# Running the last two tiles of a three-matrix layer as a Strassen scheme of seven products

## The edit

Tiles 3 and 4 (the last two of 512 tokens) are no longer run by groups. They form one two-by-two product by Strassen's scheme: two halves of the 512 inputs, pairs of 128-output blocks, the two tiles. There are nine steps (a matrix and a pair of output blocks each) of seven products, each product 6 matmuls of 512 columns. For each step a 512 KB slice of the weights is loaded once more, four weight sums are made on VectorE, ScalarE makes the high parts and GpSimd the low parts. Four token sums are made once. Seven PSUM results go out by three copies (ScalarE), three additions and, from the second matrix on, maxima (VectorE). The attention of tiles 2, 3 and 4 (12 pairs) is placed beside the 36 groups of tiles 1 and 2, ending 5.5 groups before their end; the values of tiles 3 and 4 go to a raw float32 buffer instead of the split one. w_out's two parts are made in six pieces on ScalarE and GpSimd during the steps.

```diff
+PLAIN = 3
+S_TILE = MOST
+S_FROM = TOK * FIRST_PIECE[PLAIN]
+S_STEPS = GROUPS // 2
...
-SPREAD = {1: (3.1, 0.92), 2: (3.84, 1.35), 3: (3.93, 2.3), 4: (0.41, 2.66)}
-LEAD = {1: 2, 2: 1, 3: 2, 4: 2}
-LAG = {1: (1.26, 0.62), 2: (2.06, 0.98), 3: (3.84, 1.26), 4: (2.9, 1.73)}
+SPREAD = (3.1, 0.92)
+REST = (2.5, 5.5)
+LEAD = {1: 2, 2: 2, 3: 2, 4: 2}
+LAG = {1: (1.26, 0.62), 2: (1.85, 0.9), 3: (1.85, 0.9), 4: (1.85, 0.9)}
...
+END = LAYER1_AT[PLAIN]
+AHEAD = {
+    "SP": {"s_in0": END - 11.9, "s_in1": END - 5.9},
+    "ACT": {"s_hi0": END - 10.5, "s_hi1": END - 2.4, "xs_hi0": END - 11.2, "xs_hi1": END - 5.05, "xs_hi6": END - 4.4,
+            "xs_hi2": END - 4.2, "xs_hi3": END - 3.4, "xs_hi4": END - 3.3, "xs_hi5": END - 3.2},
+    "DVE": {"s_sum0": END - 10.6, "s_sum1": END - 4.3, "t_of0": END - 5.1, "t_of1": END - 5.0, "t_of2": END - 4.9,
+            "xs_lo0": END - 11.0, "t_of3": END - 4.2, "xs_lo3": END - 2.9, "xs_lo5": END - 2.3},
+    "POOL": {"s_lo0": END - 10.4, "xs_lo1": END - 4.9, "xs_lo2": END - 4.0, "xs_lo4": END - 3.1, "xs_lo6": END - 3.0,
+             "s_lo1": END - 2.2},
+}
...
+    if a == 1:
+        first, last = SPREAD
+        return first + (GROUPS * GROUP[0] - last - first) * u / (PAIRS - 1)
+    first, last = LAYER1_AT[1] + REST[0], LAYER1_AT[PLAIN] - REST[1]
+    return first + (last - first) * (n - 2 * PAIRS) / (ALL_PAIRS - 2 * PAIRS - 1)
...
+    s_banks = [(wide[i][:, 0:S_TILE], wide[i][:, S_TILE:2 * S_TILE], p_ps[i][:, 0:S_TILE]) for i in range(2)]
...
+        elif kind == "s_in":
+            n, pair = s_weight(i)
+            if i < 2:
+                eng.wait_ge(l1_done, GROUPS * (PLAIN - 1) + C1 * (i + 1))
+            else:
+                eng.wait_ge(s_lo, 4 * (i - 1))
+            eng.dma_start(s_raw[i % 2][:, :, :], w_dram[n][:, :, 2 * P * pair:2 * P * (pair + 1)]).then_inc(s_in[i % 2], 16)
...
-        sp.wait_ge(x_lo, ALL_PAIRS)
+        load(sp, "s_in", 2)
+        for m in range(PRODUCTS):
+            sp.wait_ge(xs_lo[m], 1)
         sp.dma_start(stage[:, 0:C1 * DM].rearrange("p (c n) -> p c n", c=C1),
                      w_out.rearrange("(c p) n -> p c n", p=P)).then_inc(wo1_in, 16)
-        sp.wait_ge(wo1_lo, 1)
+        for step in range(3, S_STEPS):
+            load(sp, "s_in", step)
+        sp.wait_ge(wo1_lo, C1)
...
+        def s_product(g, m):
+            a, c, d = s_banks[g % 2]
+            if m == 0:
+                pe.wait_ge(s_lo, 4 * (g + 1))
+                if g < 2:
+                    pe.wait_ge(maxed, NB * ALL_STEPS)
+                    pe.wait_ge(p_copied, ALL_STEPS)
+                    pe.wait_ge(x_hi, ALL_PAIRS)
+                else:
+                    pe.wait_ge(s_added, 3 * (g - 1))
+                    pe.wait_ge(*s_last(g - 2))
+            elif m == 2:
+                pe.wait_ge(s_copied, 3 * g + 1)
+            elif m == 4:
+                pe.wait_ge(s_copied, 3 * g + 2)
+            elif m == 5:
+                pe.wait_ge(s_copied, 3 * g + 3)
+            elif m == 6:
+                pe.wait_ge(s_added, 3 * g + 2)
+            if g == 0:
+                pe.wait_ge(xs_lo[m], 1)
+            bank = (a, c, a, d, a, d, a)[m]
+            for kc in range(2):
+                for x, (wp, xp) in enumerate(PASSES):
+                    mm = pe.matmul(bank, s_w[g % 2][:, wp, W_OF[m], kc, :], xs[:, m, xp, kc, :],
+                                   start=(m in (0, 1, 3) and kc == x == 0), stop=(kc == 1 and x == 2),
+                                   skip_group_check=True)
+            mm.then_inc(s_made, 1)
+
+        for g_at in range(S_STEPS):
+            for m in range(PRODUCTS):
+                s_product(g_at, m)
...
+        def s_hi_part(g, part):
+            to, raw = s_w[g % 2], s_raw[g % 2]
+            if part == 0:
+                act.wait_ge(s_in[g % 2], 16 * (g // 2 + 1))
+                after(act, s_made, PRODUCTS * (g - 1))
+                hi(to[:, 0, A11:A12 + 1, :, :].rearrange("p a k n -> p (a k) n"), raw[:, :, 0:P]).then_inc(s_hi, 1)
+            elif part == 1:
+                hi(to[:, 0, A22, :, :], raw[:, 2:4, P:2 * P]).then_inc(s_hi, 1)
+            else:
+                act.wait_ge(s_sum_of, 4 * (g + 1))
+                hi(to[:, 0, S1:S4 + 1, :, :].rearrange("p a k n -> p (a k n)"), s_add[g % 2][:, :, :, :].rearrange("p a k n -> p (a k n)"))\
+                    .then_inc(s_hi, 1)
+
+        def xs_hi_of(m):
+            if m == 0:
+                act.wait_ge(l1_done, GROUPS * (PLAIN - 1))
+                act.wait_ge(x_hi, PAIRS * PLAIN + 2)
+            else:
+                act.wait_ge(valued, ALL_PAIRS)
+                act.wait_ge(x_hi, ALL_PAIRS)
+            if m in (2, 3, 4, 5):
+                act.wait_ge(xt_sum, (2, 3, 1, 4)[m - 2])
+            hi(xs[:, m, 0, :, :], xs_from(m)).then_inc(xs_hi, 1)
+
+        def s_copy(g, n):
+
+            act.wait_ge(s_made, PRODUCTS * g + (1, 3, 4)[n])
+            if g > 0:
+                act.wait_ge(*s_done(g - 1, (0, 2, 1)[n]))
+            a, _, d = s_banks[g % 2]
+            act.activation(s_part[:, n, :], (a, a, d)[n], ACT.Copy).then_inc(s_copied, 1)
+
+        def s_last_out(g):
+            act.wait_ge(s_made, PRODUCTS * (g + 1))
+            act.activation(s_out(g, 0, 1), s_banks[g % 2][0], ACT.Copy).then_inc(s_last_act, 1)
+
+        def wo1_part(c):
+            act.wait_ge(wo1_in, 16)
+            hi(wo1[:, 0, c, :], stage[:, c * DM:(c + 1) * DM]).then_inc(wo1_hi, 1)
...
+        for g_at in range(S_STEPS):
+            if g_at > 0 and s_first(g_at - 1):
+                s_last_out(g_at - 1)
+            after_this = g_at + 1 if 2 <= g_at + 1 < S_STEPS else None
+            if after_this is not None:
+                s_hi_part(after_this, 0)
+            s_copy(g_at, 0)
+            if after_this is not None:
+                s_hi_part(after_this, 1)
+                s_hi_part(after_this, 2)
+            if g_at == S_STEPS - 1:
+                h1_parts(0)
+            s_copy(g_at, 1)
+            s_copy(g_at, 2)
+            if 2 <= g_at < 2 + C1:
+                wo1_part(g_at - 2)
+        act.wait_ge(*s_done(S_STEPS - 1, 2))
+        act.wait_ge(*s_last(S_STEPS - 1))
+        act.wait_ge(s_made, PRODUCTS * S_STEPS)
...
+        def part_sums(g):
+            dve.wait_ge(s_in[g % 2], 16 * (g // 2 + 1))
+            after(dve, s_lo, 4 * (g - 1))
+            raw = s_raw[g % 2]
+            a11, a12, a21, a22 = (raw[:, 2 * k:2 * k + 2, f * P:(f + 1) * P] for f in range(2) for k in range(2))
+            s1, s2, s3, s4 = (s_add[g % 2][:, i, :, :] for i in range(4))
+            dve.tensor_tensor(s1, a21, a22, ALU.add).then_inc(s_sum_of, 1)
+            dve.tensor_tensor(s3, a11, a21, ALU.subtract).then_inc(s_sum_of, 1)
+            dve.wait_ge(s_sum_of, 4 * g + 1)
+            dve.tensor_tensor(s2, s1, a11, ALU.subtract).then_inc(s_sum_of, 1)
+            dve.wait_ge(s_sum_of, 4 * g + 3)
+            dve.tensor_tensor(s4, a12, s2, ALU.subtract).then_inc(s_sum_of, 1)
+
+        def x_sum(i):
+            b11, b12, b21, b22 = (x_block(k, tile) for k in range(2) for tile in range(2))
+            if i == 0:
+                dve.wait_ge(x_hi, PAIRS * (PLAIN + 1) + 2)
+                dve.tensor_tensor(t_of(0), b12, b11, ALU.subtract).then_inc(xt_sum, 1)
+            elif i == 1:
+                dve.wait_ge(x_hi, ALL_PAIRS)
+                dve.wait_ge(xt_sum, 1)
+                dve.tensor_tensor(t_of(1), b22, t_of(0), ALU.subtract).then_inc(xt_sum, 1)
+            elif i == 2:
+                dve.tensor_tensor(t_of(2), b22, b12, ALU.subtract).then_inc(xt_sum, 1)
+            else:
+                dve.wait_ge(xt_sum, 2)
+                dve.tensor_tensor(t_of(3), b21, t_of(1), ALU.subtract).then_inc(xt_sum, 1)
+
+        def xs_low(m):
+            dve.wait_ge(xs_hi, XS_HI_ORDER.index(m) + 1)
+            lo(xs[:, m, 1, :, :], xs_from(m), xs[:, m, 0, :, :]).then_inc(xs_lo[m], 1)
+
+        def s_add_of(g, n):
+
+            _, c, d = s_banks[g % 2]
+            a = s_banks[g % 2][0]
+            dve.wait_ge(s_made, PRODUCTS * g + (2, 5, 6)[n])
+            dve.wait_ge(s_copied, 3 * g + (1, 3, 3)[n])
+            at = (0, 2, 1)[n]
+            to = s_out(g, *((0, 0), (1, 1), (1, 0))[n]) if s_first(g) else s_part[:, at, :]
+            dve.tensor_tensor(to, (c, a, d)[n], s_part[:, at, :], ALU.add).then_inc(s_added, 1)
+
+        def s_max_of(g, n):
+            to = s_out(g, *((0, 0), (1, 1), (1, 0))[n])
+            dve.wait_ge(s_added, 3 * g + n + 1)
+            dve.tensor_tensor(to, s_part[:, (0, 2, 1)[n], :], to, ALU.max).then_inc(s_max, 1)
+
+        def s_last_out(g):
+            to = s_out(g, 0, 1)
+            dve.wait_ge(s_made, PRODUCTS * (g + 1))
+            dve.wait_ge(*s_last(g - 1))
+            dve.tensor_tensor(to, s_banks[g % 2][0], to, ALU.max).then_inc(s_last_dve, 1)
...
+        for g_at in range(S_STEPS):
+            s_add_of(g_at, 0)
+            if not s_first(g_at):
+                s_max_of(g_at, 0)
```

(176 more changed lines are left out.)

4 lines of the change are left out of this document (2 added, 2 removed).

## The computation

```python
# q, k, v: (4, 8, 576, 64)
scores = where(0 <= qpos - kpos < 64, q @ k.T / 8, -1e9)
attn   = softmax(scores) @ v                  # x: (2304 tokens, 512)
h      = max(max(x @ w1, x @ w2), x @ w3)     # layer 1: 512 -> 768, three matrices
y      = h @ w_out                            # layer 2: 768 -> 512
g      = y @ w_in2                            # layer 3: 512 -> 2048
g      = g if g >= 1, 0 if g <= -1, else (g + 1)^2 / 4
out    = g @ w_out2                           # layer 4: 2048 -> 512
```

## The kernel as it stood

| | before |
|---|---|
| median of 3 runs | 745.41 us |
| profiled execution's span | 743.4 us |
| PE busy (matmuls) | 736.2 us (99%), 4706 instructions |
| DVE, ACT, POOL busy | 302.1, 329.9, 309.0 us |
| layer 1's matmuls of 512 columns (L566) | 864, 205.4 us |
| the chain that ended last | PE 96%, ACT 2%, DVE 1%, DMA 1% |

### Profiler output for the unedited kernel

How to read it: one execution, slowest core, us unless ns; L and a number is a source line. 1 busy time by engine, 2 the same in 40 slices (tenths; PEclk the granted TensorE clock), 3 DMA queues, 4 the chain that set the end, 5 groups by cost and what they waited for, 6 DMA issues and landing times.

```text
span 743.4 us, 12661 instructions
## 1 busy us (share of the span) xinstructions
PE 736.2 (99%) x4706; PEld 653.0 (88%) x4706; DVE 302.1 (41%) x746; ACT 329.9 (44%) x795; POOL 309.0 (42%) x237
## 2 busy tenths in 40 slices
PE   8999999999999999999999999999999999999998
PEld 6998888888888888999999889989899898999986
DVE  5642242243222024353147522645644453266334
ACT  6854444354520201454255543474554455245332
POOL 4631121111110520565068752676774376267321
PEclk9999999999999999999999999999999999999999
DMA  9842221221002100110011020011210004001302
GB/s 339 299 158 82 99 89 59 63 86 39 21 0 86 57 1 0 57 56 0 0 57 58 0 86 1 1 72 42 79 64 2 1 0 152 19 2 57 114 0 86
DMA packets 24040, 46.18 MB, mean 62 GB/s; under 512 B 2224, under 2 KB 3632, under 8 KB 23984
## 3 DMA queue, kind: packets, MB, share of 16 engines
q1 hardware_dynamic: 23552, 44.97, 17.7%
q10 hardware_dynamic: 432, 0.46, 0.2%
HBM read 37.55 MB, written 7.86 MB: 61 GB/s over the span
## 4 chain that ended last, share of the span: by engine, by line
PE 96%; ACT 2%; DVE 1%; DMA 1%; issue 0%; POOL 0%; ACTq 0%; DVEq 0%
PE wide L566 29%; PE wide L647 26%; PE bank L627 24%; PE wide L600 10%; PE bank L538 2%; PE wide L514 2%; PE bank L523 2%; ACT prob L669 1%; PE wide L551 1%; DMA q<-q_dram 1%; DVE part_in L994 0%; ACT pT L684 0%; DVE prob L878 0%; POOL prob L1053 0%; ACT safe L678 0%
## 5 line engine op out<-in xcount | busy, mean ns | idle before, releaser
L566 PE MATMUL wide<-xT,w 128*128 128x512 f32 (+1 forms) x1032 | 228.4, 377 | 0.0
L566 PEld LDWEIGHTS wide<-xT,w 128*128 128x128 f32 x1032 | 180.5, 188 | 34.3 <-issue 1.7
L647 PE MATMUL wide<-w4s,gT 128*128 128x512 f32 x864 | 205.6, 391 | 0.0
L647 PEld LDWEIGHTS wide<-w4s,gT 128*128 128x128 f32 x864 | 161.4, 188 | 32.1 <-POOL gT L1045 0.5
L1045 POOL TENSOR_TENSOR gT<-g,gT 128x384 fp32r<-128x384 f32 x96 | 111.3, 1169 | 175.4 <-ACT gT L664 175.4
L627 PE MATMUL bank<-yT,w3s 128*128 128x384 f32 x1008 | 183.5, 336 | 0.0
L627 PEld LDWEIGHTS bank<-yT,w3s 128*128 128x128 f32 x1008 | 177.1, 188 | 4.1 <-DVE g L986 0.3
L968 DVE TENSOR_TENSOR pu<-bank,pu 128x384 f32<-128x384 f32 x72 | 40.1, 557 | 174.9 <-PE bank L627 173.0
L1053 POOL TENSOR_TENSOR prob<-prob,row_inv 128x512 f32<-128x512 f32 x36 | 38.1, 1063 | 152.7 <-DVE row_inv L884 152.6
L791 ACT ACTIVATE g_sq<-g_sq,half 128x384 f32<-128x384 f32 x96 | 58.9, 616 | 85.4 <-DVE g_sq L980 83.4
L898 DVE TENSOR_TENSOR h<-wide,h 128x512 f32<-128x512 f32 (+1 forms) x60 | 38.1, 634 | 94.1 <-PE wide L566 93.9
(11 more groups left out here) (56 smaller groups left out, 538.6 us busy)
## 6 DMA issues: line engine op xcount, KB each, us to landing
v<-v_dram SPq DMA_DIRECT2D x36, 256.0 KB, 4.0
raw<-w_dram SPq DMA_DIRECT2D x16, 512.0 KB, 3.6
h<-moe_w_dram SPq DMA_DIRECT2D x12, 384.0 KB, 6.5
k<-k_dram SPq DMA_DIRECT2D x16, 288.0 KB, 5.1
q<-q_dram SPq DMA_DIRECT2D x16, 256.0 KB, 4.5
part_dram<-o_sb SPq DMA_DIRECT2D x12, 256.0 KB, 2.0
part_in<-part_dram SPq DMA_DIRECT2D x2, 1536.0 KB, 6.8
out_dram<-part_in SPq DMA_DIRECT2D x11, 256.0 KB, 2.0
```

The costliest lines, as they stand in the source:

```text
L566: mm = pe.matmul(acc[bank][:, cols], w123[:, wp, w, kc, c * P:(c + 1) * P], xT[:, x_side(t), xp, kc, 0:TOKENS[t]], start=(kc == x == 0), s ...
L647: mm = pe.matmul(acc4[b], gT[:, k, gp, tb * P:(tb + 1) * P], w4s[pair_f(g) % HALF_F][:, wp, f, :], start=(first and x == 0), stop=(last an ...
```

## Forecast, written ahead of the run

The prediction took TensorE to bound the kernel and summed -11.7 + 1 + 1.5 + 1 to about -8 to -9.5 us. It took 736.5 us, range 733.3 to 741.5.

## Measured

Change in run time: +1.3%.

The changed kernel takes 754.52 us (754.2 to 756.96) beside 745.38 us (745.31 to 746.8) of the kernel before: a ratio of 1.0128, with a 95% interval of 1.0111 to 1.0145. It is slower by 9.1 us, where 736.5 us was forecast.

A forecast was written before the change was run, and what follows sets the result against it.

The forecast's parts named there:

- What the scheme removes: Layer 1's products: 378 matmuls replace 432; the 54 removed, at 0.217 us each, take 11.7 us off the path.
- The price of VectorE's sums at the hand-over: Before the first step: about 5.6 us of VectorE sums between two maxima, so TensorE waits 1 to 2 us for a bank.
- The steps: In the nine steps: sums ahead of the addition the seventh product needs cost 0.1 to 0.2 us a step, 1 us in all.
- The denser attention: The 12 attention pairs, now about every 10.6 us: ScalarE's exponentials and the rest fit, so up to 1 us of waits.
- The rival named in the prediction: VectorE and GpSimd slow each other, 1.5 us late in each step, attention stalls TensorE: near 749 us; slower had chance 0.06.

## Afterwards

### Why the prediction was wrong

**What the scheme removes was right, a little undersized.** 54 matmuls on the path were priced at 0.217 us each, 11.7 us, from the count of 46 in a stretch of 10 us. Such a count takes in the ones cut at both edges. The chain of the changed kernel has 24 of them in 5.44 us, 0.227 us each, so 12.2 us went. (The chain of the trace before has 252 in 57.35 us, 0.228 us each.)

**The price of VectorE's sums at the hand-over was the step that failed.** At the end of tile 2, the last tile run by groups, two token sums and the four weight sums of step 1 stand in VectorE's order between two maxima that each free a bank for TensorE. The prediction took the weight sums at no more than 0.96 us and the token sums at 1.3 us, put 5.6 us of work between the two maxima, and expected a wait of 1 to 2 us. In the changed kernel three of the weight sums took 2.5 us and one token sum 2.9, 11.9 us lay between the maxima, and TensorE waited 9.4 us in one piece. The cause is that VectorE's operations with both inputs in SBUF were held until GpSimd's operation ended, and GpSimd was making low parts of 1,024 elements, at 2.4 to 2.9 us each, at that very time. With GpSimd's low parts there and in the steps cut to 16 elements, and VectorE's order and work kept, the same operations took 3.8 us between the two maxima, the wait was 1.2 us and the kernel took 736.86 us. That one number carries the main cause: 17.7 us of the 754.52 came from VectorE being held by GpSimd in front of work that TensorE waited for. The forecast of 736.5 us lies near that, partly by luck: 12.2 us went where 11.7 were priced, no step waited where 1 us was put in, and the attention's waits were 1.5 us and not 1.

**The trace before had the sign.** A row with a mean of 964 ns for two weight sums of layer 3, of the same shape, was read as a ceiling. It was the mean of two operations, one held and one not. From 300 to 345 us of the trace before, one of them stands alone:

```profile
L926 DVE TENSOR_TENSOR s_sums<-raw 128x256 f32<-128x256 f32 x1 | 1.5, 1510 | 0.0
```

The last of the four sums, of the same shape, took 424 ns on average there, from 60 to 320 us:

```profile
L930 DVE TENSOR_TENSOR s_sums<-raw,s_sums 128x256 f32<-128x256 f32 x2 | 0.8, 424 | 0.1
```

A factor of 3.6 between equal shapes is not a property of the operation, but of what ran beside it. GpSimd had low parts of 512 elements from 308.46 to 314.81 us, when the sum of 1510 ns ran (312.70 us), and nothing from there to 317.60 us, when the fourth took 0.42 us. Its last two before the pause:

```profile
312.46 2.35 POOL L1045 TENSOR_TENSOR w3s<-raw,w3s 128x512 fp32r<-128x512 f32 x2
```

At 291.7 us, before GpSimd had any such work, all four sums took 0.42 us each.

**The steps were undersized for the same reason.** The prediction saw that the sums stand ahead of the addition that the seventh product waits for, and priced that at 1 us in all. Six of the nine steps waited, 5.8 us, and after each wait the restart of TensorE cost some 0.3 us more (18 matmuls in 4.39 us instead of 4.08). With the four sums of each step placed behind that addition, and no other edit, the kernel took 747.99 us, 6.5 us less. There they also met GpSimd less often: the first of them took 930 ns on average instead of 1513.

**The clock was not foreseen.** Behind the long wait the granted clock was 0.50, and 36 matmuls took 10.39 us instead of 8.45; filling the idle time with 40 unused matmuls kept it at 1.00 and brought the median from 754.52 to 753.44 us.

**The denser attention was sized nearly right:** up to 1 us was expected, and its waits are 1.5 us.

**The prediction's own sums are loose.** Its terms, -11.7 + 1 + 1.5 + 1, make -8.2 us and so 737.2 us; no term stands for the further 0.7 us down to 736.5. At its prices the two token sums and four weight sums come to 6.4 us and not 5.6, and VectorE's work in a step, seven operations of 0.69 us and four of 0.96, to 8.7 us and not 7.8. None of this is the size of the miss.

The sum: 12.2 us gone; 9.4 (wait at the end of tile 2) + 1.9 (clock) + 5.8 (waits in the steps) + 2.1 (seven restarts) + 1.5 (attention) = 20.7 us given back, for 21.3 us needed to end 9.1 us later. Some 0.6 us is not assigned. The rival named in the prediction, that VectorE and GpSimd slow each other, was the true one, but the sum had nothing for it; slower was given a chance of 0.06, and the rival's 749 us had the loss mainly in the steps, whereas the larger part fell at the end of tile 2.

With the weight sums moved in both places (step 1's behind the maxima at the end of tile 2, the others behind the second addition of their step), the same work took 742.41 us, 3.3 us less than the kernel before the change. So what made the change slower was where VectorE's sums stood, beside GpSimd's low parts and ahead of what TensorE waited for, and not the scheme of seven products. A wait of 3.7 us is left at the end of tile 2. There VectorE's two token sums take 2.95 and 3.38 us, where they take 1.2 us each with GpSimd's low parts cut, so they are held too; moving them was not tried.

### What to carry to other kernels

Work handed to VectorE and GpSimd at the same time is not parallel where VectorE reads both inputs from SBUF, as its 256-column sums did (0.42 us alone, 2.5 us beside GpSimd's low parts of 1,024 elements): cost each such operation by the length of the GpSimd operation beside it, and keep those operations out of the queue ahead of anything that frees a bank for TensorE. Better still, place them where GpSimd is idle. Look for equal shapes with unequal times in the trace before: 424 and 1510 ns for 256 columns were the sign here. A count of matmuls in a short stretch overstates their rate (46 in 10 us gave 0.217 us, a run of 252 gives 0.228 us); take the interval from a long run of them.

### What the runs showed of the hardware

A 256-column sum on VectorE took 0.42 us alone, 1.5 us beside GpSimd operations of 512 elements and 2.5 us beside those of 1,024: its time follows the size of the neighbour's operation, not its own. Its neighbour pays less: GpSimd's low parts of the weight sums, 512 elements, took 1.45 us on average among VectorE's sums (16 of them), and 1.28 us for the two left whole in the run with the others cut to 16 elements.

The clock's price did not follow the length of the wait. After 9.4 us idle the next 36 matmuls took 10.39 us, and 10.35 us in a second kernel; after 3.7 us idle they took 9.94 us in one kernel and 10.98 us in another, against 8.45 to 8.47 us at full clock. These are single executions, and the last two kernels are the same up to that point, so their difference is one between executions. Shortening the wait from 9.4 to 3.7 us did not bring the clock back.
